# Riding steps: output columns placed by chunk and head parity, state products issued in pairs

## What was changed

The place of an output block in X, Y and Z is chosen by the parity of the chunk and of u: even u go to X (even chunks) or Y (odd chunks), odd u to the upper slots of X and Y for chunks 0 and 1, and to Z for chunks 2 to 5. The state products are issued in new groups, with an even and an odd u in turn where both are at hand, and one more count of y_done (N_Y is 6). The copies follow the places: ScalarE waits for all outputs and copies the even heads and the first two chunks of the odd ones, VectorE copies chunks 2 to 5 of the odd ones. Step 0 keeps its places; its last count goes up by 2.

```diff
--- before.py
+++ after.py
@@ -36,7 +36,7 @@
 N_OFF, N_ASM, N_KT = 4, 4, 3
 DX, DY, PICKS = 1, 2, {1: 3, 2: 4, 4: 5, 8: 6, 16: 7}
 N_STATE = (11, 10)
-N_KV, N_Y, N_XC, N_YC = 3, 5, 4, 2
+N_KV, N_Y, N_XC, N_YC = 3, 6, 4, 2
 
 
 PLACE = ((0, 0), (1, 0), (0, U), (1, U), (2, 0), (2, U))
@@ -212,6 +212,27 @@
         def of_heads(i, z, u0, u1):
 
             return y_banks(i)[z].rearrange("p (two u t) -> p two u t", two=2, u=U)[:, :, u0:u1, :]
+
+        def y_place(c, u):
+
+            if u % 2 == 0:
+                return c % 2, c // 2 * 2 + u // 2
+            if c < 2:
+                return c, 6 + u // 2
+            return 2, u // 2 * 4 + c - 2
+
+        def even_heads(par):
+
+            chunks = x_raw[:].rearrange("p m (c two t) -> p two c m t", c=NB, two=2)
+            return (chunks[:, par, :, 0:3:2], BANKS[par][:, 0:NC * CH].rearrange("p (c m t) -> p c m t", c=NB, m=2))
+
+        def odd_heads(u, first):
+
+            dst = x_raw[:, 1, :] if u == 1 else y3[:, 0, :]
+            if not first:
+                return dst[:, 2 * CH:T], Z[:, u // 2 * 4 * CH:(u // 2 + 1) * 4 * CH]
+            at = (6 + u // 2) * CH
+            return dst[:, 0:2 * CH].rearrange("p (c t) -> p c t", c=2), psum[:, 5:7, at:at + CH]
 
         def kv_view(i, c):
 
@@ -429,15 +450,15 @@
 
                 def y_copy(i, z):
 
-                    act.wait_ge(y_done, i * N_Y + (N_Y - 1 if z == 0 else N_Y))
-                    if z == 0 and (type(i) is not int or i > 0):
+                    if z == 0:
+                        act.wait_ge(y_done, i * N_Y + N_Y)
                         if type(i) is int and i == 1:
                             act.wait_ge(xlo_first, KT)
                         else:
                             act.wait_ge(xlo_done, i * KT - KT)
                         gaps_filled(act, i - 1)
-                    act.activation(tokens(x_raw[:], z), of_heads(i, z, 0, KT), ACT.Copy).then_inc(xc_done, 1)
-                    act.activation(tokens(y3[:], z), of_heads(i, z, KT, U), ACT.Copy).then_inc(xc_done, 1)
+                    act.activation(*odd_heads(3 if z == 0 else 1, True), ACT.Copy).then_inc(xc_done, 1)
+                    act.activation(*even_heads(z // 2), ACT.Copy).then_inc(xc_done, 1)
 
                 def first_split():
 
@@ -606,7 +627,7 @@
                 act.wait_ge(y3d_first, 1)
                 for m in range(2):
                     act.dma_start(x_raw[112:128, m, :], y3[64 + 16 * m:80 + 16 * m, 0, :]).then_inc(gap_first, 16)
-                act.wait_ge(y_done, N_Y - 1)
+                act.wait_ge(y_done, N_Y - 2)
                 for a in range(2):
                     act.activation(*x_first_rows(0, a), ACT.Copy).then_inc(xc_done, 1)
                 act.wait_ge(y_done, N_Y)
@@ -761,10 +782,9 @@
                 def y_copy(i):
 
                     dve.wait_ge(y_done, i * N_Y + N_Y)
-                    if type(i) is not int or i > 0:
-                        gaps_filled(dve, i - 1)
-                    dve.tensor_copy(tokens(x_raw[:], 1), of_heads(i, 1, 0, KT)).then_inc(yc_done, 1)
-                    dve.tensor_copy(tokens(y3[:], 1), of_heads(i, 1, KT, U)).then_inc(yc_done, 1)
+                    gaps_filled(dve, i - 1)
+                    for u in (3, 1):
+                        dve.tensor_copy(*odd_heads(u, False)).then_inc(yc_done, 1)
 
                 def first_split():
                     for m in range(KT):
@@ -1116,49 +1136,67 @@
                 def outputs(b, i, half):
 
                     def place(c, u, a):
-                        z, slot = PLACE[c]
+                        z, slot = y_place(c, u)
                         to = 64 * (a ^ (u % 2))
-                        at = (slot + u) * CH
-                        return y_banks(i)[z][to:to + D, at:at + CH]
-
-                    def from_scores(c, u, a):
+                        return BANKS[z][to:to + D, slot * CH:(slot + 1) * CH]
+
+                    def from_scores(c, u, a, first):
                         rows = slice(64 * (c % 2), 64 * (c % 2) + 64)
                         return pe.matmul(place(c, u, a), v_sb[rows, c // 2, u, a, :], scores[rows, u, c // 2, a, :],
-                                         start=c in (0, 1, 4) and u == 0, stop=False, skip_group_check=True)
-
-                    def from_state(c, u, a):
-                        rows = slice(64 * a, 64 * a + D)
-                        return pe.matmul(place(c, u, a), state[rows, (c - 1) % NC, u, :],
-                                         r[rows, a, u, c * CH:(c + 1) * CH], start=False, stop=True, skip_group_check=True)
+                                         start=first, stop=False, skip_group_check=True)
+
+                    def from_states(cus):
+                        for c, u in cus:
+                            if half == 1 or c > 0:
+                                for a in range(2):
+                                    rows = slice(64 * a, 64 * a + D)
+                                    mm = pe.matmul(place(c, u, a), state[rows, (c - 1) % NC, u, :],
+                                                   r[rows, a, u, c * CH:(c + 1) * CH],
+                                                   start=False, stop=True, skip_group_check=True)
+                        return mm
+
+                    def heads(cs, us):
+                        return [(c, u) for c in cs for u in us]
+
+                    EVEN, ODD = (0, 2), (1, 3)
+                    x_even, x_odd = heads((0, 2, 4), EVEN), heads((0,), ODD)
+                    y_even, y_odd = heads((1, 3, 5), EVEN), heads((1,), ODD)
+                    z_upper, z_lower = heads((2, 4), ODD), heads((3, 5), ODD)
+                    upper, lower = z_upper + x_even + x_odd, y_even + y_odd + z_lower
+                    opening = (x_even[0], y_even[0], z_upper[0])
+
+                    def in_turn(one, other):
+                        return [cu for both in zip(one, other) for cu in both]
 
                     pe.wait_ge(asm_done, i * N_ASM + N_ASM)
-                    if is_first(i):
-                        pe.wait_ge(off_done, N_OFF)
-                    else:
-                        pe.wait_ge(state_done, states_before(b, half) + N_STATE[half])
+                    pe.wait_ge(state_done, states_before(b, half) + N_STATE[half])
                     pe.sem_inc(level_open, 1)
-                    for n, pair in enumerate(((4, 1), (0, 3), (2, 5))):
-                        if n == 2:
+                    for n in range(2 * NC):
+                        if n == 8:
                             pe.wait_ge(y_done, i * N_Y + 1)
                             pe.sem_inc(level_open, 1)
-                        for u in range(U):
-                            for a in range(2):
-                                for c in pair:
-                                    mm = from_scores(c, u, a)
-                        if n != 1:
+                        for a in range(2):
+                            for cu in (upper[n], lower[n]):
+                                mm = from_scores(*cu, a, cu in opening)
+                        if n in (3, 7, 11):
                             mm.then_inc(y_done, 1)
-                    if is_first(i):
-                        pe.wait_ge(state_done, N_STATE[0])
-                    for n, (even, odd) in enumerate((((0, 2), (1, 3)), ((4, 5), (0, 2)), ((1, 3), (4, 5)))):
-                        pe.wait_ge(y_done, i * N_Y + 2 + n)
+                    pe.wait_ge(y_done, i * N_Y + 2)
+                    pe.sem_inc(level_open, 1)
+                    from_states(y_odd).then_inc(y_done, 1)
+                    pe.wait_ge(y_done, i * N_Y + 3)
+                    pe.sem_inc(level_open, 1)
+                    z_odd = z_upper + z_lower
+                    from_states(in_turn(x_even, z_odd[0:6])).then_inc(y_done, 1)
+                    pe.wait_ge(y_done, i * N_Y + 4)
+                    pe.sem_inc(level_open, 1)
+                    from_states(in_turn(y_even[0:2], z_odd[6:8]))
+                    if half == 1:
+                        from_states(y_even[2:4])
+                        pe.wait_ge(y_done, i * N_Y + 5)
                         pe.sem_inc(level_open, 1)
-                        for u in range(0, U, 2):
-                            for z in range(2):
-                                for c, uu in ((even[z], u), (odd[z], u + 1)):
-                                    if half == 1 or c > 0:
-                                        for a in range(2):
-                                            mm = from_state(c, uu, a)
-                        mm.then_inc(y_done, 1)
+                        from_states(in_turn(x_odd, y_even[4:6])).then_inc(y_done, 1)
+                    else:
+                        from_states(y_even[2:6]).then_inc(y_done, 1)
...
@@ first_outputs
-                        mm.then_inc(y_done, 1)
+                        mm.then_inc(y_done, 2 if n == 2 else 1)
```

## The computation

```python
for t in range(S):
    cur = np.einsum('bhd,bhe->bhde', u[None] * kt, vt)
    y[:, :, t] = np.einsum('bhd,bhde->bhe', rt, state + cur)
    state = wt[:, :, :, None] * state + np.einsum('bhd,bhe->bhde', kt, vt)
...
x = y.transpose(0, 2, 1, 3).reshape(3072, 384)
h = x @ w_in                                # 384 x 2048
x = np.where(h > 0, h, np.exp(np.minimum(h, 0)) - 1) @ w_out
h = x @ w_in2
return (h * (1 / (1 + np.exp(-1.702 * h)))) @ w_out2
```

## Baseline

| what | value |
|---|---|
| time, median of 3 runs | 984.94 us (981.86 to 988.96) |
| the profiled execution | 987.21 us, span 985.4 us |
| granted TensorE clock, mean | 0.977 |
| TensorE busy (matmul) | 944.1 us, 96% |
| VectorE busy | 549.9 us, 56% |
| ScalarE busy | 457.0 us, 46% |
| chain of waits: TensorE | 89% of the span; state products (line 1131) 2%, scores products (line 1126) 1% |

### Profiler output for the unedited kernel

The page is one execution under the profiler, slowest core; times in us unless marked ns, Lnnn a source line. Parts: engine busy times, 40 slices in busy tenths (PEclk is TensorE's granted clock), DMA queues, the critical chain, the costliest instruction groups (busy, mean ns, idle before and its releaser), DMA issues.

```text
span 985.4 us, 27121 instructions
## 1 busy us (share of the span) xinstructions
PE 944.1 (96%) x11872; PEld 917.9 (93%) x11872; DVE 549.9 (56%) x908; ACT 457.0 (46%) x874; POOL 93.7 (10%) x109
## 2 busy tenths in 40 slices
PE   3699899999999999999999999999999999999998
PEld 3589899999899999999999999999999999999998
DVE  7888576686576675766854434343434343434333
ACT  2537645537437456455465764333333333333332
POOL 1089200000000000000000541000000000000000
PEclk8589899999999999999999999999999999999999
DMA  6453211211211403212004620000000000000000
GB/s 182 91 153 87 52 59 27 56 51 26 58 51 26 104 2 64 67 26 56 27 2 151 232 74 1 25 1 24 0 24 0 24 0 10 14 1 25 1 25 25
DMA packets 15799, 47.30 MB, mean 48 GB/s; under 512 B 2864, under 2 KB 6832, under 8 KB 15696
## 3 DMA queue, kind: packets, MB, share of 16 engines
q1 hardware_dynamic: 13680, 40.85, 14.9%
q0 software_dynamic: 1536, 4.50, 1.7%
q10 hardware_dynamic: 480, 0.40, 0.2%
HBM read 35.71 MB, written 8.85 MB: 45 GB/s over the span
## 4 chain that ended last, share of the span: by engine, by line
PE 89%; POOL 4%; issue 2%; DVE 2%; DMA 1%; ACT 1%; SPq 0%; DVEq 0%; POOLq 0%
PE psum L1244 39%; PE psum L1231 39%; POOL w_split L361 4%; PE psum L1019 3%; PE psum L1131 2%; PE psum L1126 1%; PE psum L981 1%; PE psum L1097 1%; PE psum L1062 1%; DMA staging<-weights_dram 1%; DMA arena<-k_channels_dram 1%; ACT blocks L420 1%; PE psum L1055 0%; DVE arena L680 0%; DVE blocks L734 0%
## 5 line engine op out<-in xcount | busy, mean ns | idle before, releaser
L1231 PE MATMUL psum<-x_hi,w_split 128*128 128x384 f32 x1536 | 395.4, 338 | 2.2 <-issue 2.0
L1244 PE MATMUL psum<-g_hi,w_split 128*128 128x384 f32 x1536 | 392.6, 337 | 0.0
L1231 PEld LDWEIGHTS psum<-x_hi,w_split 128*128 128x128 f32 x1536 | 281.3, 189 | 3.4 <-issue 3.4
L1244 PEld LDWEIGHTS psum<-g_hi,w_split 128*128 128x128 f32 x1536 | 278.2, 189 | 0.0
L1231 PE MATMUL psum<-x_lo,w_split 128*128 128x384 f32 x768 | 263.7, 343 | 5.0 <-DVE x_lo L772 3.3
L1244 PE MATMUL psum<-g_lo,w_split 128*128 128x384 f32 x768 | 261.8, 341 | 0.0
L796 DVE TENSOR_TENSOR g_lo<-gate,g_hi 128x384 fp32r<-128x384 f32 x256 | 149.5, 584 | 118.3 <-ACT g_hi L479 118.3
L479 ACT ACTIVATE g_hi<-gate 128x384 fp32r<-128x384 f32 x256 | 134.5, 525 | 170.8 <-DVE gate L791 88.2
L789 DVE TENSOR_TENSOR gate<-expo,psum 128x384 f32<-128x384 f32 x128 | 70.9, 554 | 162.6 <-ACT expo L475 162.6
L1231 PEld LDWEIGHTS psum<-x_lo,w_split 128*128 128x128 f32 x768 | 144.7, 188 | 5.6 <-issue 3.4
L1244 PEld LDWEIGHTS psum<-g_lo,w_split 128*128 128x128 f32 x768 | 144.8, 189 | 3.1 <-issue 0.9
(11 more groups left out here) (91 smaller groups left out, 477.9 us busy)
## 6 DMA issues: line engine op xcount, KB each, us to landing
v_sb<-v_tokens_dram SPq DMA_DIRECT2D x8, 576.0 KB, 5.9
arena<-w_channels_dram SPq DMA_DIRECT2D x14, 288.0 KB, 4.8
arena<-k_channels_dram SPq DMA_DIRECT2D x14, 288.0 KB, 4.7
arena<-r_channels_dram SPq DMA_DIRECT2D x14, 288.0 KB, 4.7
x_scratch<-x_sb SPq DMA_DIRECT2D x7, 576.0 KB, 3.4
arena<-x_scratch SPq DMA_DIRECT2D x1, 4032.0 KB, 12.5
staging<-weights_dram SPq DMA_DIRECT2D x9, 384.0 KB, 3.4
blocks<-weights_dram SPq DMA_DIRECT2D x9, 384.0 KB, 4.0
```

The lines of the kernel that those rows point to most:

```text
L1231: mm = pe.matmul(hidden(f), w_tile(f, lo, m * P), xx, start=n == 0, stop=n == 3 * KT - 1)
L1244: mm = pe.matmul(acc(to, m), w_tile(f, lo, (KT + m) * P), gg, start=f == 0 and n == 0, stop=f == NF - 1 and n == 2)
```

## Expected

TensorE, 96% busy, was taken to bound the kernel. Each step gains 1.15 - 0.23 - 0.17, about 0.75 us; seven riding steps give 5.3 us, so 979.6 us, range 975.5 to 984.5.

## On the chip

About level: a run takes 0.32% less time than it did.

| what | before | after |
|---|---|---|
| median of 20 runs, us | 985.3 (981.45 to 988.96) | 981.9 (978.96 to 985.87) |
| ratio of after to before | | 0.9968 (95%: 0.9956 to 0.9979), 3.2 us |
| span of the profiled execution, us | 985.4 | 983.0 |
| its granted TensorE clock | 0.977 | 0.977 |
| seven riding output stages, sum, us | 31.3 | 28.5 |

The kernel got faster by 0.3%, in the forecast direction and inside the range (975.5 to 984.5), but by 3.2 us (2.1 to 4.3 by the interval) where the sum said 5.3.

The account below looks back on a forecast made before the run.

Parts of the forecast that it names:

- the sum: Forecast total for TensorE's output stages: about 0.75 us gained a step, 5.3 us over seven riding steps.
- The open waits: Output stage on TensorE: three waits for the group just issued each stop issue about 0.4 us, 1.15 us a step.
- The slots: State products on TensorE: an even-odd pair or a lone product costs about 0.115 us; 12 become about 14, plus 0.23 us.
- The 0.17 us left open: Wait after the two odd products of Y: two slots cover 0.23 of 0.4 us, leaving 0.17 us a step.
- the gap in half 1 would stay as it was: Step at 514 us: a stall before a state group, 0.26 us of TensorE without a releaser, was expected to stay.
- the full 0.75 us: Net gain claimed for each riding step's output stage on TensorE: 1.15 - 0.23 - 0.17 us.
- Copies off the path: ScalarE's first copies (0.49 and 0.27 us) start later but eat only slack, as it idles 2.67 us behind the copies.
- The way to the other side: Slower case: double-cost unpaired products or bank neighbours, ScalarE holding the next tile; 0.6 us lost a step, 989 us; no separate chance.

## Afterwards

### Why the direction was right and the size too large

**The main cause.** The change makes TensorE's waits between groups of small products ask for groups issued earlier. Each such wait had stopped the issue of products for about 0.4 us. Without them the output stage fell from 4.0 us to between 3.07 and 3.25 in the three riding steps of half 0 (2, 4 and 6). With the waits alone put back to the newest group the kernel took 985.01 us beside 984.45 of the kernel before (ratio 1.0005, 0.9992 to 1.0018), where the change had given 0.9968 (0.9956 to 0.9979): the gain is theirs, within these intervals.

**The open waits, three a step at 0.4 us: right.** With them back, half 0 stages took 4.16 us, 1.0 more.

**The slots, 0.115 us for a pair of products or one alone: right in price.** In stages free of other waits, four slots more cost 0.44 us. The count was slightly off: if products pair across the groups, as those four slots say they do, the new order has 13 slots in either half and not 14. The 0.17 us left open behind the two odd products was about right: 0.13 us in step 2 and 0.16 in step 6, taken from the starts of the single products. With 13 slots the sum is 1.15 - 0.12 - 0.17 = 0.86 us a step; half 0 stages gained 0.76 to 0.93.

**The term that was mis-sized: that the gap in half 1 would stay as it was.** The forecast saw a gap of 0.26 us without a releaser and counted the full 0.75 us for all seven steps. But TensorE's code comes in packets of 16.4 KB, 256 instructions; in the three stages the products went on 2.5 to 2.7 us after a packet had moved, and small products use up 256 instructions in about 1.9 us (128 records at 15 ns). In half 1 the gap begins 133 records into the stage (150 in step 7), so by the count of 128 one border lies at record 5 (22), near the start of the stage, and the next one at the gap. The next block's arrival sets the end there, so that a shorter way to it only makes the gap longer: from 0.59, about 0.25 and 0.26 us to 1.05, 0.78 and 1.28. In step 3 the gap ends at the same time from the start of the stage in both kernels (3.52 and 3.47 us). In step 7 it ends 0.5 us later than before (3.40 and 3.90), which is why that stage got longer; why the code came later there is open. Of 3 x 0.75 = 2.25 us forecast for these three steps, they gave 0.01 together (0.35, -0.01 and -0.33); all seven stages gave 2.9 us, beside the 3.2 of the measured time. Moving the code by 64 instructions took the gaps out of half 1 (3.25 us a stage) and put them into half 0; the gap's record moved by half the number of instructions, modulo 128. With the outputs of half 1 issued nine dense matmuls later in both kernels, no gap is left in the stages of steps 3, 5 and 7, and the change takes 5.5 us out of the seven stages (29.2 to 23.7) and 5.4 us off the median (984.91 to 979.52; 3.8 by the ratios, so that the times alone would not exclude the old 3.2). The stages are near the 5.3 of the sum.

The Trainium skill, page "Runtime: NRT & Kernel Launch", section "Instruction fetch mechanics", says that instructions come in blocks of 256 (16 KiB), the next one fetched while the current one runs, and that the cost of crossing a border is mostly hidden. The packet size and the period of 256 instructions agree with it; "mostly hidden" does not hold for these stages, with 0.78 to 1.28 us idle at a border. By that rule the forecast of 5.3 us would have stood.

**Copies off the path: right.** ScalarE now starts all its output copies behind the last group, and still idles 3.68 us behind them. With 1.0 us of ScalarE work more in each step (1.37 us idle left) the kernel took 983.53 us beside 986.61 of the kernel before (0.9978), within the interval of the change itself, and the way over the six steps grew by 0.5 us.

**The way to the other side (unpaired products at twice a slot, ScalarE holding the next tile): did not happen.** Issued without pairs, the kernel took 981.24 us, 0.9957 of before. That is no proof that pairing is worth nothing: without it half 1 needs four slots more, of which those ahead of the gap are hidden in it. The Trainium skill, page "TensorEngine Tiling (Array Packing)", section "Available Configurations", lists four independent 64 x 64 tiles; the slots agree, since products of an even and an odd head use all four, and those of one head two.

**What stays open.** Single executions scatter by 7 us, more than the change. Part of it may be the clock; no run separates that. In the profiled executions of before and after the granted clock was 0.50 to 0.55 from 20 to 45 us. Later on it was 0.66 in that of before from 250 to 255 us, behind the gap of step 3, and 0.66 in that of after from 515 to 520, behind the gap of step 7; from 120 to 560 us the other five-microsecond stretches were at full clock in both. In one execution with the outputs of half 1 later it was at full clock up to 975 us, at the start too, and the span was 976.2 us. Whether the shorter gaps make such dips rarer was not measured. Why 32 increments at the start cost 5.4 us against before (990.36 and 984.99) is told only in part by the gaps in the stages and in the levels. How much of a shorter output stage comes back as a gap in the small stages behind it was seen in single cases only (1.45 and 1.46 us with the outputs of half 1 later). The new placement under the old order of products was not tried; some neighbours would then write one bank.

### What to carry to other kernels

A semaphore wait for the group issued just before costs TensorE its pipeline (0.4 us here); put other work between a group and the wait for it, and keep tiny products of disjoint tiles as neighbours. Before crediting the saving to every copy of a stage, look for gaps that start at the same record whatever is computed, and for an instruction packet 2.5 us ahead of their end: there a shorter way to the border is worth nothing, until the code or the stage is moved by part of a block. Moving a dense block of matmuls to the other side of the stage does that without an instruction more; filler instructions cost (0.15 us each in a row, 0.04 between matmuls). Either way the next border falls somewhere else, so look at the other small stages as well before and after.

### What the runs showed of the hardware that was not expected

- TensorE's code arrives in 16.4 KB packets; at a late block the products went on 2.2 to 2.9 us after the last packet had moved, in all 29 gaps inside the output stages of steps 2 to 7, over all the kernels here. Small products use up a block faster than that (1.9 us), dense ones take 22 us for it (0.17 us a record).
- A TensorE semaphore increment costs 153 ns in a row on an idle engine, and about 38 ns between dense matmuls.
- Small products pair with their neighbour of other parity, across the ends of lists and groups too: counted so, the unpaired order has four slots more in half 1 (17 against 13) and lasts 0.44 us longer; counted group by group it would be six (20 against 14), 0.69 us.
